# Exponential ahead of the copy of transposed probabilities on ScalarE, in the steps with a value run

### What is the reference?

```python
q_bits = (np.einsum('bhsd,dk->bhsk', q, proj) > 0)      # 6 bits, also for k
mask = q_bucket[:, :, :, None] == k_bucket[:, :, None, :]
scores = scale * np.matmul(q, k.transpose(0, 1, 3, 2))
scores = np.where(mask, scores, -1000000000.0)
attn = np.exp(scores - np.max(scores, axis=-1, keepdims=True))
attn = attn / (np.sum(attn, axis=-1, keepdims=True) + 1e-09)
attn_out = np.matmul(attn, v)
...
# x: [1536, 512]; each token goes to the expert of its highest logit
h = np.maximum(np.einsum('ecd,edf->ecf', disp, w1), 0.0)
y = np.einsum('ecf,efd->ecd', h, w2)
out[i] = gate_w[i] * y[expert_idx[i], pos[i]]
```

### What does the change do?

In steps 3, 5, 7, 9 and 11 ScalarE's program issues the exponential of tile t ahead of the copy of the second transpose bank of tile t-2, where the step has a value run on TensorE (in the first pair only steps 9 and 11). Steps 0, 1, 2, 4, 6, 8 and 10 keep their order. No other engine's program is changed.

```diff
                 for t in range(TILES):
                     if prev and t in (2, 8):
                         xT_copy(i - 1, t // 8, prev_warm)
+
+                    run_first = t in (3, 5, 7, 9, 11) and (prev or t > 8)
+                    if run_first:
+                        exp(i, t, par, warm)
                     if t >= 2:
                         pT1_copy(i, t - 2, warm)
                     elif prev:
                         pT1_copy(i - 1, TILES - 2 + t, prev_warm)
                     if nxt and t in PREP_STEPS:
                         prep_high(i + 1, PREP_STEPS.index(t), prep_ps)
-                    exp(i, t, par, warm)
+                    if not run_first:
+                        exp(i, t, par, warm)
```

### What does the profiler show before the change?

The page is one execution under the profiler, slowest core; times in us unless marked ns, Lnnn a source line. Parts: engine busy times, 40 slices in busy tenths (PEclk is TensorE's granted clock), DMA queues, the critical chain, the costliest instruction groups (busy, mean ns, idle before and its releaser), DMA issues.

```text
span 461.8 us, 8581 instructions
## 1 busy us (share of the span) xinstructions
PE 444.8 (96%) x2876; PEld 346.2 (75%) x2877; DVE 331.4 (72%) x691; ACT 267.3 (58%) x556; POOL 79.0 (17%) x93
## 2 busy tenths in 40 slices
PE   5898999999999999999999998999999999999995
PEld 2566776776676777767767676989999999989894
DVE  4986878778778777788786772985858585858551
ACT  4875766567567566666687523773737373737340
POOL 8400202103002020030046441001010101010101
PEclk9999999999999999999999999999999999999999
DMA  7666487666966789729762437467575748474300
GB/s 137 139 142 154 97 181 215 143 152 200 194 151 177 163 242 306 191 81 204 216 249 70 184 141 262 169 212 270 170 273 161 280 154 293 143 299 132 130 1 32
DMA packets 58548, 82.10 MB, mean 178 GB/s; under 512 B 29350, under 2 KB 32406, under 8 KB 58520
## 3 DMA queue, kind: packets, MB, share of 16 engines
q1 hardware_dynamic: 54424, 75.03, 57.5%
q0 software_dynamic: 2240, 6.31, 3.5%
q10 hardware_dynamic: 1856, 0.40, 0.4%
HBM read 47.24 MB, written 17.08 MB: 139 GB/s over the span
## 4 chain that ended last, share of the span: by engine, by line
PE 86%; DVE 4%; DMA 3%; SPq 3%; ACT 1%; issue 1%; POOL 1%; POOLq 0%; ACTq 0%; DVEq 0%
PE score_ps L1383 17%; PE score_ps L1397 17%; PE pv_ps L1184 14%; PE score_ps L1156 14%; PE pT_ps L1169 13%; SPq L279 2%; PE prep_ps L1098 2%; PE score_ps L1313 1%; PE prep_ps L1201 1%; PE pT_ps L1369 1%; PE score_ps L1335 1%; PE prep_ps L1202 1%; PE prep_ps L1119 1%; SPq L283 1%; DMA lo_hi<-split 1%
## 5 line engine op out<-in xcount | busy, mean ns | idle before, releaser
L780 DVE TENSOR_REDUCE one_negmax<-score_ps 128x1 f32<-128x768 f32 x96 | 91.1, 949 | 18.8 <-PE score_ps L1156 18.6
L550 ACT ACTIVATE probs<-score_ps,exp_coef 128x768 f32<-128x768 f32 x96 | 95.4, 994 | 3.9 <-DVE exp_coef L783 2.7
L562 ACT ACTIVATE probsT<-pT_ps 128x384 f32<-128x384 f32 x96 | 47.3, 493 | 75.1 <-PE pT_ps L1169 75.0
L1169 PEld LDWEIGHTS pT_ps<-ident,probs 128*128 128x128 f32 x576 | 64.7, 140 | 30.7 <-issue 19.3
L1169 PE MATMUL pT_ps<-ident,probs 128*128 128x128 f32 x576 | 81.2, 277 | 1.2 <-DVE probsT L793 1.1
L1184 PE MATMUL pv_ps<-probsT,v_in 128*64 128x384 f32 x384 | 72.5, 499 | 0.0
L793 DVE COPY probsT<-pT_ps 128x384 f32<-128x384 f32 x96 | 53.2, 554 | 23.7 <-PE pT_ps L1169 22.5
L1156 PE MATMUL score_ps<-hi_mask 128*128 128x384 f32 x192 | 57.6, 381 | 3.0 <-DMA hi_mask<-mask_rows 1.1
L439 POOL TENSOR_TENSOR whole<-split 128x384 f32<-128x384 f32 x28 | 28.0, 999 | 166.1 <-DVE split L747 166.1
L686 ACT ACTIVATE w_hi<-w_raw 128x512 fp32r<-128x512 f32 x56 | 35.0, 626 | 30.9 <-PE score_ps L1397 30.1
L1156 PE MATMUL score_ps<-lo_hi 128*128 128x384 f32 x192 | 49.4, 338 | 0.0
(11 more groups left out here) (175 smaller groups left out, 692.2 us busy)
## 6 DMA issues: line engine op xcount, KB each, us to landing
w_raw<-in_moe_w SPq DMA_DIRECT2D x16, 2048.0 KB, 8.6
lo_hi<-split SPq DMA_DIRECT2D x29, 384.0 KB, 7.0
dispatch<-zero_row SPq DMA_DIRECT2D x6, 1028.0 KB, 6.2
hi_mask<-split SPq DMA_DIRECT2D x14, 384.0 KB, 6.9
slots<-dispatch SPq DMA_DIRECT2D x7, 514.0 KB, 3.7
q_in<-in_q SPq DMA_DIRECT2D x32, 96.0 KB, 3.1
v_in<-in_v SPq DMA_DIRECT2D x8, 384.0 KB, 3.5
out_moe<-zero_row SPq DMA_DIRECT2D x6, 512.0 KB, 6.5
```

Of the source, the lines that this page charges most:

```text
L550: act.activation(probs[:, t % NP, :].rearrange("p (a c) -> p a c", a=2), score_ps[t % 2][:, :, 0:HALF], ACT.Exp, bias=exp_coef[:, t, 1:2], ...
L562: act.activation(probsT[:, j // JH, h, JH:J, (j % JH) * P:(j % JH + 1) * P], pT_ps[1][:, 0:HALF].rearrange("p (a c) -> p a c", a=JH), ACT. ...
L780: ve.tensor_reduce(one_negmax[:, t, 1:2], score_ps[t % 2][:, :, 0:HALF], AX.XY, ALU.max, negate=True).then_inc(s.max_done, 1)
L1169: last = pe.transpose(pT_ps[bank_n][:, a * P:(a + 1) * P], probs[:, t % NP, kt * P:(kt + 1) * P], ident[:])
```

### How long did it take before?

| quantity | before |
|---|---|
| time, median of 3 runs (lowest to highest) | 464.65 us (463.6 to 465.29) |
| the profiled execution | 463.75 us, span 461.8 us |
| TensorE matmul (PE) busy | 444.8 us, 96% |
| VectorE (DVE) busy | 331.4 us, 72% |
| ScalarE (ACT) busy | 267.3 us, 58% |
| chain that ended last, by engine | PE 86%, DVE 4%, DMA 3% |
| exponentials (L550) | 96, mean 994 ns |
| copies of the second bank (L562) | 96, mean 493 ns |
| maxima (L780) | 96, mean 949 ns |
| PE waits of L1156 for L550, all over the span | 1.1 us, 5 times, longest 0.3 us |

### What was predicted before the run?

The prediction took TensorE to bound the stages where the change acts. From 464.65 us it added 3.0 for stalls and subtracted 1.6 for earlier score starts: 466.0 us, range 463.2 to 468.6.

### Did it help?

Change in run time: +0.42%.

The changed kernel takes 465.71 us (median of 15 runs, 465.47 to 467.9) against 463.73 us before (15 runs, 463.41 to 465.37): 2.0 us slower, a ratio of 1.0042 with a 95% interval of 1.0031 to 1.0054. The profiled execution has a span of 466.0 us against 461.8; it is one of the longer executions of the changed kernel, and 1.75 us of the difference of the spans lie before the first exponential coefficient (18.58 us into the span, before 16.83), where nothing was changed.

What follows compares the result with a forecast made beforehand.

Steps and rivals of the forecast that it cites:

- ScalarE's order counts only through TensorE: Stages where the change acts: TensorE busy 35.00 of 35.00 us; ScalarE's order matters only by starting TensorE sooner or delaying it.
- the copy keeps its place in the steps whose coefficient comes early: Step 7: coefficient ready at 181.86, over an exponential (0.99) before the copy's old start of 182.95, so no delay.
- steps 3 and 5 stall TensorE: Late coefficients in steps 3 and 5 delay the copy; in step 5 to 178.7, though TensorE needs it at 178.58.
- The size of a stall: TensorE's wait for the late copy: 0.2 to 0.3 us; two of 0.25 in each of six pairs, 3.0 us.
- The gain: Scores start sooner: 0.1 us at a pair's start, 0.1 in steps 5 and 7 together; 1.6 us over eight pairs.
- The other side: VectorE delivers coefficients earlier, absorbing the copy's delay; last pair and score starts gain 2.5 us: 462.2 us; faster by over 0.3%: 0.18.

### Why was the prediction right?

**The main cause.** The kernel became 2.0 us slower (465.71 against 463.73) because in steps 3 and 5 of the six middle pairs of heads ScalarE's copy of the second bank of transposed probabilities now stands behind an exponential whose coefficient VectorE delivers late. TensorE, which has no slack there, needs that bank for its next transposes and waits for the copy in steps 4 and 6, which cost 0.31 and 0.46 us in the sixth pair (a step is one tile of scores, twelve to a pair). With those two steps alone reordered the kernel took 466.52 us, with steps 7, 9 and 11 alone 462.89, before the change 463.71.

**That ScalarE's order counts only through TensorE** held. With steps 7, 9 and 11 reordered ScalarE's wait ahead of the exponentials rose from 3.9 to 27.1 us, and the kernel took 0.8 us less.

**That the copy keeps its place in the steps whose coefficient comes early** held. The prediction read it off step 7, where the coefficient came at 181.86, more than an exponential of 0.99 us ahead of the copy's old start at 182.95, and charged nothing for steps 9 and 11 either. For step 9 that is not so in every pair: without steps 3 and 5 in the change, the transposes after step 9 still waited 0.39 us in the first pair, where that coefficient is late, and stretched by 0.11 us in the seventh.

**That steps 3 and 5 stall TensorE** held as the mechanism. The prediction shifted the exponential and the copy on paper and compared the copy's end (178.7) with the moment at which TensorE wants the bank (178.58). Moving VectorE's row sums out of the way of the maximum of step 5, with ScalarE's new order kept, took the time from 465.71 to 463.94 us; the same move in the old order changed nothing (463.64 against 463.71).

**The size of a stall was taken too small in the step from copy to transposes.** The prediction had 0.2 to 0.3 us for each, 0.5 a pair, 3.0 in all. In the sixth pair they were 0.31 and 0.46, 0.77 together, and the waits of the weight loads in all twelve places of the six pairs sum to 4.5 us. Two things make the difference, read in the sixth pair.

The first is the moment at which the bank is wanted. The prediction took the start of the matmul, 0.41 us after the transposes begin, but it is the weight load that waits for the copy, and it goes ahead of its matmul (178.01 against 178.17 for the first). In the changed kernel the load for the first bank ends 0.26 us after the transposes begin (181.61 + 0.41 against 181.76), and the load for the second would have followed it: 0.15 us sooner than reckoned, in both steps. When the load is held, its lead is lost: the load stood idle 0.46 us, the matmuls only 0.22, and the next group came 0.46 late.

The second is the coefficient of step 5. The prediction left it where it was against TensorE, 0.28 us after the start of its step's transposes (177.03 against 176.75); it came 0.42 after (180.77 against 180.35), another 0.14 us. The coefficient of step 3 stayed at 0.25, which fits step 4 losing 0.31 us and step 6 0.46. The first and the last of the six pairs bear this out: there the coefficient of step 5 came 0.29 after, and the wait was 0.34.

**The gain was taken too small as well.** The prediction allowed 0.2 us a pair, 1.6 in all. In the sixth pair the start alone gave 0.20; 0.11 more came back at the scores of step 5, which follow their preparation unit after 0.25 us instead of 0.36, and the last pair gave 0.43. What the sixth pair loses net is 0.42 us, not the 0.30 that the prediction's terms make. Its terms said 1.4 us slower (3.0 lost, 1.6 gained), the measurement 2.0: loss and gain were both taken too small, and the two errors cancelled in part.

**That the time itself came so near is luck.** The prediction gave 466.0 us, and 465.71 was measured. But it started from 464.65 us, the median of three runs, where fifteen runs of the same kernel give 463.73. From there its own terms make 465.1 us. A start 0.9 us too high and a loss 0.6 us too small cancelled in part.

**The other side,** that VectorE would run ahead of the held TensorE and absorb the copy's delay, did not happen. The stall of step 4 delays the preparation unit behind it, and with it VectorE's split of that unit's result: the coefficient of step 5 starts 2.98 us after that unit's matmuls in both kernels (177.03 against 174.05, 180.77 against 177.79). So it came no earlier against TensorE but later, in five of the six pairs by 0.13 to 0.14 us; in the last of them it came 0.11 us sooner, and the transposes waited all the same.

### What carries over to other kernels?

An engine that runs in order and has time to spare can still hold the bottleneck: before swapping two of its instructions, take from the trace when the one that goes first can start, add both durations, and compare with the moment at which the bottleneck wants the second. Do it step by step; here three of five steps of the same edit gain 0.8 us and two lose 2.8 us, and the two are those where VectorE has extra work ahead of the coefficient. Do it also for the pairs at either end, whose steps are timed otherwise. Measure the wanted moment at the weight load, not at the matmul.

### What did the runs show of the hardware?

The stall hides in TensorE's busy time. The matmul groups of the transposes went from 81.2 us busy to 84.7 with the same 576 matmuls, while the waits of their matmuls for the copy sum to 1.0 us in five waits; TensorE stands at 96% busy in both kernels. In step 4 the changed kernel's timeline shows one unbroken group, 1.13 us long where it was 0.82, and only the weight load shows the gap:

```profile
176.83 1.13 PE L1174 MATMUL pT_ps<-ident,probs 128*128 128x128 f32 x6
...
177.41 0.31 PEld L1174 LDWEIGHTS pT_ps<-ident,probs 128*128 128x128 f32 x3 [0.33 <-ACT probsT L562]
```

The Trainium skill, "Perfetto Trace Analysis", section "Tensor Engine Instruction (MATMUL, LD_WEIGHTS)", says that the profiler estimates the end of a TensorE instruction rather than observing it, so that its time is a model. No run here shows an end as it was. What the traces show is that the records of the six matmuls overlap, and how much of a wait that covers: one matmul is recorded at 279 ns on average (277 before), six of them at 0.82 us together. A held group spreads out instead of showing a gap. Where a wait stands on both rows, the matmuls' is 0.23 to 0.24 us shorter than the weight load's: 0.22 for 0.46, 0.15 for 0.39 in the first pair's step 10 with steps 7, 9 and 11 reordered, and 0.42 for 0.65 in the last pair's step 8 with the row sums moved.
